# First batch of an attention, gated and expert kernel: decay as a TensorE product, a fixed mask, normalisation on GpSimd, and three gated products begun early

## The edit

For the 8 heads of batch 0 only: the cumulative sum times 8 is split once into three parts (high, middle, rest). Two DMAs per head bring its three rows into a left operand (three part rows, three rows of -1 or 1) and a right operand, and each score chunk gets a third pass with six rows that adds 8 (cum of the key's row taken off that of the query's) in the float32 sum. As written, the left operand is the buffer's first half and the right its second. The decay tile holds only the mask (0, and a large negative value above the diagonal), set once. GpSimd no longer makes the decay of these heads; it normalises units 0, 2 and 3, and VectorE unit 1, where ScalarE had units 0 and 3 and VectorE 1 and 2. The low part of k moves from GpSimd to VectorE. After the last head of the batch alone, three of the gated layer's first four products are begun with three of their four slices of 128 rows (27 matmuls), placed between the last head's items. Several lags change, and the weights' high and low parts are cut at another item.

```diff
-ON_SCALAR, ON_SCALAR_LATER = (0, 3), (2,)
+ON_POOL, ON_SCALAR_LATER = (0, 2, 3), (2,)
...
+LAST_ALONE = "T2p A0 T3p S0 S1 A1 P0p A2 P1p S2"
+EARLY = [(0, 0), (0, 1), (1, 0)]
+EARLY_KT = KT - 1
...
-    return items + items_of("T2p T3p " + NEXT_ORDER, NH)
+    return items + items_of(LAST_ALONE, NH)
...
-LAG = {"exp": (2, 1), "turned_hi": (0, 0), "x_hi": (0, 0), "tanh": (0, 0), "qk_hi": (0, 2),
-       "v_hi": (2, 1), "g_hi": (0, 1), "gated_hi": (2, 2), "bias": (0, 0),
+LAG = {"exp": (3, 1), "turned_hi": (1, 0), "x_hi": (1, 0), "tanh": (0, 0), "qk_hi": (1, 2),
+       "v_hi": (3, 1), "g_hi": (0, 1), "gated_hi": (2, 2), "bias": (0, 0),
        "turned_lo": (0, 1), "x_lo": (0, 1), "add": (0, 1), "norm": (2, 2), "k_lo": (0, 1),
-       "silu": (1, 1), "value": (1, 1), "gated_lo": (2, 3), "norm_scalar": (3, 3), "decay": (3, 1),
-       "q_lo": (0, 1), "v_lo": (2, 2), "g_lo": (1, 1)}
+       "silu": (1, 1), "value": (1, 1), "gated_lo": (2, 3), "norm_scalar": (3, 3), "norm_pool": (2, 2), "decay": (2, 1),
+       "q_lo": (0, 1), "v_lo": (2, 2), "g_lo": (3, 1)}
...
-                return (0, 0, a - 2) if (kind, b) == ("T", 1) and 2 <= a < GP + 2 else None
+                return (0, 0, a - 2) if (kind, b) == ("S", 3) and 2 <= a < GP + 2 else None
...
+            def load_rows(j):
+
+                if j == 0:
+                    sp.wait_ge(s_one, 4)
+                    sp.wait_ge(s_clo, 1)
+                need(sp, s_score, NU * (j - 1))
+                row = CPART[j:j + 1, :, :].bitcast(F32)
+                sp.dma_start(CROW[j % 2][0:3, 0, :].bitcast(F32), row).then_inc(s_row[j % 2], 16)
+                sp.dma_start(CROW[j % 2][3:6, 1, :].bitcast(F32), row).then_inc(s_row[j % 2], 16)
...
+            pool.memset(DEC[:], 0.0).then_inc(s_maskz, 1)
+            pool.wait_ge(s_maskz, 1)
+            for t in range(NT):
+                r = ROWS[t]
+                diag = DEC[0:r, POS[t] + KEYS[t] - r:POS[t] + KEYS[t]]
+                pool.affine_select(out=diag, in_=diag, compare_op=ALU.is_ge, fill=INV_SCALE * MASKED,
+                                   base=0, pattern=[[-1, r]], channel_multiplier=1).then_inc(s_mask, 1)
...
+            def norm_pool(i, j, u):
+
+                par = j % 2
+                pool.wait_ge(s_rec, heads(i, j, NU, u + 1))
+                for t in UNITS[u]:
+                    r = ROWS[t]
+                    p = PRB[0:r, POS[t]:POS[t] + KEYS[t]]
+                    last = pool.tensor_scalar(p, p, PREC[0:r, par, t:t + 1], None, ALU.mult)
+                last.then_inc(s_normp, 1)
...
             def work(i, lag, kind, a, b):
-                if kind == "S" and head_exists(i, a + 1) and behind(i, lag, "decay"):
+                if kind == "S" and head_exists(i, a + 1) and not alone_scores(i, a + 1) and behind(i, lag, "decay"):
                     decay(i, a + 1, b)
...
-                if (kind, b) == ("S", 3) and head_exists(i, a + 1) and behind(i, lag, "k_lo"):
+                if (kind, b) == ("S", 3) and head_exists(i, a + 1) and not first_batch(i) and behind(i, lag, "k_lo"):
                     pool.wait_ge(s_qlo, heads(i, a + 1, 1, 1))
                     k_lo(pool, i, a + 1)
...
             act.activation(CUM[:], FG[:], ACT.Ln).then_inc(s_ln, 1)
+            act.wait_ge(s_cum, 1)
+            act.activation(CPART[:, 0, :], CUM[:], ACT.Copy, scale=INV_SCALE).then_inc(s_chi, 1)
+            act.wait_ge(s_cres, 1)
+            act.activation(CPART[:, 1, :], CRES[:], ACT.Copy).then_inc(s_cmid, 1)
...
+            dve.wait_ge(s_chi, 1)
+            dve.scalar_tensor_tensor(out=CRES[:], in0=CUM[:], scalar=INV_SCALE, in1=CPART[:, 0, :].bitcast(F32),
+                                     op0=ALU.mult, op1=ALU.subtract).then_inc(s_cres, 1)
+            dve.wait_ge(s_cmid, 1)
+            dve.tensor_tensor(CPART[:, 2, :], CRES[:], CPART[:, 1, :].bitcast(F32), ALU.subtract).then_inc(s_clo, 1)
...
+                if (kind, b) == ("S", 3) and first_batch(i) and behind(i, lag, "k_lo"):
+                    k_lo(dve, i, a + 1)
...
-                        last = three(PS[0:r, off + a:off + a + n],
-                                     [(QKS[:, w, PARTS * t:PARTS * t + r], k) for w in (0, 2)], True, True)
+                        passes = [(QKS[:, w, PARTS * t:PARTS * t + r], k) for w in (0, 2)]
+                        if alone_scores(i, j):
+                            passes.append((CROW[j % 2][:, 0, PARTS * t:PARTS * t + r], CROW[j % 2][:, 1, a:a + n]))
+                        last = three(PS[0:r, off + a:off + a + n], passes, True, True)
...
+            def gated_early(m):
+
+                f, kind = EARLY[m]
+                pe.wait_ge(s_bias, heads(-1, NH - 1, NU, min(m + 3, NU)))
+                pe.wait_ge(s_xl, 2 * (2 * EARLY_KT))
+                pe.wait_ge(s_glo, groups(0, 0, GP, GVP))
+                passes = []
+                for k in range(EARLY_KT):
+                    hi, lo = g_weights(0, kind, k, f)
+                    xh, xl = x_place_kt(0, 0, XH, k), x_place_kt(0, 0, XL, k)
+                    passes += [(hi, xh), (hi, xl), (lo, xh)]
+                three(bank(RING + 2 * f + kind, GC), passes, True, False)
```

More of the change, by code:

```diff
@@ L254, in build @@
         ONES = at("ones_row", O_H + 8 * SEQ, [HEADS, SEQ], F32)
+        CPART = at("cum_parts", O_X, [HEADS, 3, SEQ], F32R)
+        CRES = at("cum_rest", O_X + 12 * SEQ, [HEADS, SEQ], F32)
+        CROW = [at(f"cum_rows{i}", O_X + (16 + 8 * i) * SEQ, [6, 2, SEQ], F32R) for i in range(2)]
         TCH, TRAW, TLO = [], [], []
@@ L333, in build @@
         s_const = sem("constants_set"); s_clip = sem("forget_clipped"); s_ln = sem("log_taken")
-        s_cum = sem("cum_done"); s_nck = sem("neg_cum_done"); s_nckd = sem("neg_cum_in_dram")
+        s_cum = sem("cum_done"); s_nck = sem("neg_cum_done"); s_chi = sem("cum_hi_done"); s_cmid = sem("cum_mid_done");
+        s_cres = sem("cum_rest_done"); s_clo = sem("cum_lo_done"); s_mask = sem("mask_set"); s_maskz = sem("mask_zeroed"); s_one = sem("ones_rows_set")
+        s_row = [sem("cum_rows_loaded0"), sem("cum_rows_loaded1")]; s_nckd = sem("neg_cum_in_dram")
         s_cqt = sem("cum_turned"); s_cq = sem("cum_col_done"); s_idz = sem("ident_zeroed"); s_seen = sem("wait_seen"); s_vz = sem("v_tail_zeroed")
@@ L341, in build @@
         s_score = sem("scores_done"); s_bias = sem("scores_biased"); s_exp = sem("exp_done")
-        s_den = sem("den_done"); s_rec = sem("rec_done"); s_norm = sem("probs_normed"); s_norma = sem("probs_normed_scalar")
+        s_den = sem("den_done"); s_rec = sem("rec_done"); s_norm = sem("probs_normed"); s_norma = sem("probs_normed_scalar"); s_normp = sem("probs_normed_pool")
         s_pt = sem("probs_turned"); s_pth = sem("probs_t_hi_done"); s_ptl = sem("probs_t_lo_done")
@@ L443, in alone_scores, with normed_by @@
             return first_batch(i) and j < NH
[L445 to L451, removed]
+        def normed_by(i, j, u):
+            if alone_scores(i, j):
+                return "pool" if u in ON_POOL else "vector"
+            return "scalar" if u in ON_SCALAR_LATER else "vector"
         def normed(i, j, u):
-            mine = [x for x in range(NU) if on_scalar(i, j, x) == on_scalar(i, j, u)]
-            first = len(ON_SCALAR) if on_scalar(i, j, u) else NU - len(ON_SCALAR)
+            by = normed_by(i, j, u)
+            mine = [x for x in range(NU) if normed_by(i, j, x) == by]
+            first = len([x for x in range(NU) if normed_by(-1, 0, x) == by])
             if alone_scores(i, j):
@@ L460, in normed, with q_lo @@
             return first * NH + len(mine) * (heads(i, j, 1, 0) - NH) + mine.index(u) + 1
+        def q_lo(eng, i, j):
+            eng.wait_ge(s_qkhi, heads(i, j, 1, 1))
+            eng.tensor_tensor(QKS[:, 2, :], QKRAW[:, 0, :], QKS[:, 0, :].bitcast(F32), ALU.subtract).then_inc(s_qlo, 1)
         def k_lo(eng, i, j):
@@ L597, in load_v @@
                     "a p d -> p (a d)")).then_inc(s_v, 16)
+            def load_rows(j):
[6 more added lines that the diff above has]
+                sp.dma_start(CROW[j % 2][3:6, 1, :].bitcast(F32), row).then_inc(s_row[j % 2], 16)
             def load_cum(i, j):
                 h = heads(i, j, 1, 0)
-                need(sp, s_dsum, heads(i, j, NU, -NU))
+                need(sp, s_dsum, heads(i, j, NU, -NU) - NU * NH)
                 sp.dma_start(NCB[j % 2][:], nck_dram[bass.ds(h, 1), :].to_broadcast([PARTS, SEQ]))\
@@ L628, in _ @@
             sp.dma_start(WRAW[:], w_route).then_inc(s_wr, 16)
+            load_rows(0)
+            load_rows(1)
             sp.wait_ge(s_nck, 1)
@@ L631, in _ @@
             sp.wait_ge(s_nckd, 16)
-            load_cum(-1, 0)
-            load_cum(-1, 1)
             def work(i, lag, kind, a, b):
@@ L648, in work @@
                         load_qk(i, a + 1)
-                    if head_exists(i, a + 2):
+                    if alone_scores(i, a) and 1 <= a < NH - 1:
+                        load_rows(a + 1)
```

(50 more changed lines are left out.)

## The computation

```python
# q, k, v: (4, 8, 576, 64); f: (4, 8, 576) in 0.8 .. 1.0
scores = scale * np.matmul(q, k.transpose(0, 1, 3, 2))            # scale = 1/8
cum = np.cumsum(np.log(np.clip(f, 0.0001, 1.0)), axis=-1)
decay = cum[:, :, :, None] - cum[:, :, None, :]
scores = np.where(causal, -1000000000.0, scores + decay)
scores = scores - np.max(scores, axis=-1, keepdims=True)
attn = np.exp(scores)
attn = attn / (np.sum(attn, axis=-1, keepdims=True) + 1e-09)
x = np.matmul(attn, v)                                            # then (2304, 512)
# gated layer, 512 -> 1536 -> 512
g = x @ w_gate
x = (g * (1.0 / (1.0 + np.exp(-g))) * (x @ w_val)) @ w_out
# routing: softmax-like P over 8 experts, 8 rounds of row and column scaling
for e in range(8):
    out += P[:, e:e + 1] * (np.maximum(x @ w1[e], 0.0) @ w2[e])   # 512 -> 1024 -> 512
```

## Where the time went without the edit

| | before |
|---|---|
| median of 3 runs | 2216.1 us (2215.62 to 2217.46) |
| the profiled execution's own time | 2220.8 us |
| its span in the profile | 2219.0 us |
| TensorE busy (matmul) | 2171.2 us, 98% |
| VectorE busy | 1635.3 us, 74% |
| ScalarE busy | 997.7 us, 45% |
| GpSimd busy | 1235.3 us, 56% |
| granted clock of TensorE over the span | 0.991 |

### Its profile

The page is one execution under the profiler, slowest core; times in us unless marked ns, Lnnn a source line. Parts: engine busy times, 40 slices in busy tenths (PEclk is TensorE's granted clock), DMA queues, the critical chain, the costliest instruction groups (busy, mean ns, idle before and its releaser), DMA issues.

```text
span 2219.0 us, 34468 instructions
## 1 busy us (share of the span) xinstructions
PE 2171.2 (98%) x12402; PEld 2001.3 (90%) x12402; DVE 1635.3 (74%) x3318; ACT 997.7 (45%) x1932; POOL 1235.3 (56%) x1008
## 2 busy tenths in 40 slices
PE   5799999999999999999999999999999999999999
PEld 4699999999999898989999898999989899998998
DVE  6678878778766788777776777777777776767776
ACT  6766666666543334333343333333343333333332
POOL 6867777777545445445456544545456454544543
PEclk9799999999999999999999999999999999999999
DMA  5333333333320122222222322222222322222221
GB/s 147 94 98 114 111 113 110 112 111 109 117 67 29 58 67 67 67 67 73 70 67 67 95 67 68 74 68 67 67 67 67 98 73 67 67 67 67 69 73 60
DMA packets 142010, 178.56 MB, mean 80 GB/s; under 512 B 10448, under 2 KB 112848, under 8 KB 138768
## 3 DMA queue, kind: packets, MB, share of 16 engines
q1 hardware_dynamic: 141840, 176.36, 26.4%
HBM read 171.53 MB, written 4.79 MB: 79 GB/s over the span
## 4 chain that ended last, share of the span: by engine, by line
PE 66%; DVE 0%; issue 0%; ACT 0%; DVEq 0%
PE psum L1377 35%; PE psum L1523 31%; DVE col_stat L1229 0%; PE psum L1569 0%; DVE hidden_lo L1292 0%; DVE col_stat L1225 0%; DVE acc L1317 0%; DVE acc L1310 0%; DVE u L1279 0%; ACT hidden_hi L977 0%; DVE z L1287 0%; DVE z L1283 0%; DVE route_p L1232 0%; DVE col_stat L1222 0%; DVE col_stat L1227 0%
## 5 line engine op out<-in xcount | busy, mean ns | idle before, releaser
L751 POOL TENSOR_TENSOR w_pieces_lo<-w_pieces,w_pieces_hi 128x768 fp32r<-128x768 f32 x192 | 408.7, 2129 | 431.1 <-DVE w_pieces L1197 431.1
L1317 DVE SCALAR_TENSOR_TENSOR acc<-psum,route_p,acc 128x512 f32<-128x512 f32 x516 | 371.4, 747 | 156.1 <-PE psum L1377 156.1
L1523 PE MATMUL psum<-x_pieces_hi,w_pieces_hi 128*128 128x384 f32 x1344 | 451.6, 336 | 0.0
L1523 PE MATMUL psum<-x_pieces_hi,w_pieces_lo 128*128 128x384 f32 x1344 | 451.0, 336 | 0.0
L1377 PE MATMUL psum<-u_hi,hidden_lo 128*128 128x512 f32 x1152 | 450.2, 391 | 0.0
L1377 PE MATMUL psum<-u_hi,hidden_hi 128*128 128x512 f32 x1152 | 449.3, 390 | 0.8 <-DVE acc L1310 0.8
L1377 PE MATMUL psum<-u_lo,hidden_hi 128*128 128x512 f32 x1152 | 450.0, 391 | 0.0
L756 POOL TENSOR_TENSOR u_lo<-u_raw,u_hi 128x1024 fp32r<-128x1024 f32 x96 | 231.1, 2407 | 238.4 <-ACT u_hi L901 238.4
L1292 DVE SCALAR_TENSOR_TENSOR hidden_lo<-z,hidden_hi 128x384 fp32r<-128x384 f32 x288 | 284.2, 987 | 12.1
L1377 PEld LDWEIGHTS psum<-u_hi,hidden_hi 128*128 128x128 f32 x1152 | 216.3, 188 | 46.9 <-DVE acc L1310 1.8
L1377 PEld LDWEIGHTS psum<-u_hi,hidden_lo 128*128 128x128 f32 x1152 | 216.2, 188 | 45.4
(11 more groups left out here) (140 smaller groups left out, 4205.7 us busy)
## 6 DMA issues: line engine op xcount, KB each, us to landing
w_pieces<-w_expert SPq DMA_DIRECT2D x192, 256.0 KB, 3.2
u_raw<-w_expert SPq DMA_DIRECT2D x96, 512.0 KB, 3.6
g_raw<-w_gated SPq DMA_DIRECT2D x24, 1024.0 KB, 5.0
qk_raw<-qk SPq DMA_DIRECT2D x64, 288.0 KB, 4.3
g_raw<-w_gated SPq DMA_DIRECT2D x24, 512.0 KB, 3.6
neg_cum_rows<-neg_cum SPq DMA_DIRECT2D x32, 288.0 KB, 4.4
out<-acc SPq DMA_DIRECT2D x18, 256.0 KB, 2.0
v_raw<-v_main SPq DMA_DIRECT2D x32, 128.0 KB, 3.0
```

The source lines that it names most:

```text
L751: pool.tensor_tensor(WL[n % 2][:, a:b, :], WR[n % 2][:, a:b, :], WH[n % 2][:, a - A22:b - A22, :].bitcast(F32), ALU.subtract).then_inc(s_w ...
L1317: dve.scalar_tensor_tensor(out=acc, in0=y, scalar=p, in1=acc, op0=ALU.mult, op1=ALU.add)\
L1523: last = pe.matmul(bank(a, TH), u, v, start=m < 4 and i == 0, stop=i == len(passes) - 1, skip_group_check=True)
```

## Timing with the edit

Run time went up by 1.4%.

| | before | after |
|---|---|---|
| median | 2216.2 us (2215.62 to 2217.46, 4 runs) | 2248.47 us (2243.27 to 2250.38, 4 runs) |
| ratio to before | | 1.0142, 95% interval 1.013 to 1.0154 |
| span of the profiled execution | 2219.0 us | 2248.6 us |
| granted clock over the span | 0.991 | 0.981 |

The account below looks back on a forecast made before the run. VectorE, TensorE and the chain through a head were to set the pace, at about 10 us a head. Savings of 8 (heads), 1.5 (start) and 2.5 (end) made 12 us: 2204 us, between 2194 and 2215.

Parts of the forecast that it names:

- The step that failed first: Scores of the first batch's heads: TensorE's third pass adds half of about 3.4 us, 1.7 us a head.
- The step that failed next: First batch's heads: GpSimd and ScalarE no longer set the pace; about 10 us instead of 11, saving 8 us.
- 0.59 us from the decay sums: GpSimd's normalisation in the first batch's heads: four tiles at about 0.59 us each, 2.4 us a head.
- The start: Kernel start: loses a memory round trip and first decay, gains a splitting chain and DMA; 1 to 2 us saved.
- The early gated products: 98 to 106 us: 27 early matmuls fill perhaps 2 to 3 us of TensorE's 3.9 us idle.
- the step held: After the first 111 us: TensorE is never idle, so earlier losses or gains reach the end nearly whole.
- The strongest way to slower that was named: First batch: third pass paid fully at low clock (14 us), waits only move, giving back 10 us: 2220 us.

## Looking back

### Why the prediction was wrong

The forecast was 2204 us, 12 us faster; the kernel took 2248.5 us, 32 us slower and far outside the range of 2194 to 2215.

**Main cause: matmuls with six contracted rows stand between matmuls with 128, and TensorE loses time at every change.** The change added one six-row matmul after each of six score chunks per head, in eight heads, so twelve changes a head. With nothing altered but the third pass padded to 128 rows by zeros, the kernel took 2229.1 us, 19.4 us less; with the six-row passes of neighbouring chunks side by side, half the changes and the same matmuls, 2234.8 us, 13.7 us less; and the kernel before, with the same number of six-row matmuls of zeros added and nothing else, took 2242.6 us, 26.7 us more (changes and columns together). The 32 us are so made up of about 19.4 us for the changes of row count, 7.4 us for the rest of the third pass (2229.1 us with the padded pass, 2221.7 with none) and 5.7 us for the rest of the change. For a chunk of 512 columns, at the same low clock, the third pass took 0.72 us to the next start with six rows and 0.43 us with 128, and the two passes ahead of it 1.15 and 0.85 us: some 0.3 us a change. The Trainium skill's page "TensorEngine Tiling (Array Packing)", section "Key Properties", says that changing the tiling mode drains TensorE. The trace agrees in that TensorE stops at each change, 0.3 us at the lower clock; that a matmul with six contracted rows counts as another mode than one with 128 is my reading, and no run shows the reason for the stop.

**The step that failed first: the third pass was priced by columns, as half of two passes, 1.7 us a head.** It measured 4.3 us in the first head (7.9 us for eighteen matmuls, 3.65 for twelve), as the sum had no term for the changes of row count. The columns were sized about rightly (the 1.86 us that the price was scaled from are two units, of 384 and 512 columns, and not one): at the low clock the padded chunks of a head take 3.66 us (the first four) and 1.44 us (the last two), 5.1 us, about 1.5 more than 3.65. The same chunks with six rows take 5.65 and 2.14 us, so 2.7 us a head is the changes alone. Over eight heads that is 21.6 us, near the 19.4 us that padding saved, but the nearness is partly luck: without the stops the clock rose as well, and TensorE's waits for GpSimd's probabilities grew from 4.7 to 18.7 us. These parts were not separated. The columns cost less in the end, 7.4 us instead of some 12: in part of the heads they run at the higher clock (0.11 us for the pass over 128 columns instead of 0.21). Which share that explains is open.

**The step that failed next: that a head would take about 10 us because GpSimd and ScalarE had been the busiest engines.** A head had been read as 11 us; it took 11.6. The load of the two did fall, from 10.3 and 10.7 us in 12 us to 7.3 and 7.5, and to 8.6 and 8.1 without the third pass; but without any third pass the heads still came 11.75 us apart. Before, TensorE waited 13.1 us for the low part of k and 6.6 us for ScalarE's normalised probabilities; without the third pass it waited 19.6 us for GpSimd's normalised probabilities, as long as for both together. One tile of these takes GpSimd 1.20 us; I had taken 0.59 us from the decay sums, and ScalarE had taken 0.58. Yet GpSimd's slowness alone is not the limit either: with the normalisation back on ScalarE and VectorE, the padded kernel took 2228.3 us instead of 2229.1, no clear difference, and TensorE waited 19.3 us for VectorE's low parts instead. What a head waits for looks like a chain of dependent steps through several engines (argued from these waits, not shown step by step), and busy shares of 10.7 and 10.3 in 12 us did not show that a lighter engine would shorten it. Which part of that chain (the lags, the order of VectorE's work, or its low part of k) would have to move was not tried.

**The start was to save 1 to 2 us and costs 2.6.** The first scores begin at 13.18 us instead of 10.57: they wait for the DMA of the three rows, which follows a chain of two ScalarE and two VectorE steps. The second head begins at 24.00 us without the third pass, against 19.58 before, and this 4.4 us is nearly as much as the 5.7 us by which that kernel is slower than the one before. The rest of the 4.4 us stands in the first head, where TensorE waits 2.1 us for GpSimd's and 3.7 us for VectorE's normalised probabilities, and before waited 3.8 us for ScalarE's.

**The early gated products were rightly thought a gain, and under-sized:** 2 to 3 us forecast, 4.6 us measured by leaving them out of the padded kernel (2234.8 us). Some of the idle time that they fill is new: GpSimd makes the next batch's decay between the last head's normalisations.

**After the first batch the step held:** TensorE is seldom short of work there (idle 8.0 us of 2016 before, 7.4 after), and what the first batch lost reached the end: the last head's scores begin 29.2 us later and the profiled span is 29.6 us longer. The strongest way to slower that was named, the pass paid in full at the low clock, had the right engine and 2220 us, but not the changes of row count. No variant tried came under the kernel before; the nearest, at 2221.7 us, left the decay out.

The clock followed: padding alone raised it. In 66 to 90 us TensorE is granted 0.79 of its clock before, 0.74 with the padded pass, and 0.64 and 0.56 (its two halves) after. A matmul of the probabilities by v's 320 columns (second and third pass) took 319 ns on average before, 309 with the padded pass and 468 after, in 42 to 98 us. How much of the loss is stops and how much slower clock was not separated. TensorE reads as busy for 10.6 to 12.0 of 12 us in each such stretch from 42 to 90 us, so the busy share does not tell a stopped pipeline from a working one.

### What to carry to other kernels

Price a small extra matmul by what stands beside it, not by its columns: between six and 128 contracted rows, each change cost TensorE about 0.3 us at the lower clock; pad the operands to the neighbours' rows, or put the odd ones side by side. A busy engine need not be the limit of a chain of steps: before work is moved off it, read which wait ends last and what the chain would be without it. Take an engine's price for an operation from a row of that operation on that engine.

### What the runs showed of the hardware that was not expected

- A change between six and 128 rows costs TensorE some 0.3 us at the lower clock, and zeros in the operands make no difference to that (0.72 us to the next start for 512 columns, with either). At the higher clock the six-row pass of 128 columns takes 0.25 us to the next start (79.01 to 79.26 us in the kernel before with six-row matmuls) where a padded one takes 0.11 (75.50 to 75.61).
- The kernel before already paid for such a change where the last row tile, of 64 rows, is transposed. Its five matmuls of 64 rows and 64 columns start 0.11 us apart, but the last one is followed only after 0.24 us (23.18 to 23.42), and the 128-row score matmul of 384 columns behind it takes 0.49 us to the next start, where the one after takes 0.32: again 0.3 us at the lower clock, once a head. So not only six rows bring it.
- GpSimd multiplied 128x512 elements by a column in 1.56 us, in place, but made the decay of the same shape, an addition and a multiplication into another tile, in 0.69 us. Why was not tried.
- VectorE's low part of k and GpSimd's low part of q now start nearly together, and the one that starts second takes longer. The first two lines are from the kernel after, the last two from the padded one:

```profile
69.30 0.76 DVE L481 TENSOR_TENSOR qk_split<-qk_raw,qk_split 64x576 fp32r<-64x576 f32 x1 [0.32 <-ACT qk_split L911]
69.35 1.98 POOL L475 TENSOR_TENSOR qk_split<-qk_raw,qk_split 128x576 fp32r<-128x576 f32 x1 [4.85 <-ACT qk_split L911]
...
73.14 1.42 POOL L475 TENSOR_TENSOR qk_split<-qk_raw,qk_split 128x576 fp32r<-128x576 f32 x1 [3.10 <-ACT qk_split L914]
73.16 2.01 DVE L481 TENSOR_TENSOR qk_split<-qk_raw,qk_split 64x576 fp32r<-64x576 f32 x1
```

  The first keeps its time (0.76 us, and 1.42 where GpSimd took 1.43 before the change), the second lasts nearly as long as both. In the padded kernel TensorE waited for the low part of k, 0.8 to 0.9 us, in just the four heads where GpSimd had started first. The Trainium skill's page "SBUF — State Buffer", section "SBUF: two separate sides", says that VectorE, with two inputs in SBUF, and GpSimd, reading SBUF, share a port pair, and that whichever starts first holds it for the whole instruction while the other is blocked; the trace agrees.
- The granted clock of the profile reads 1.00 from 30 to 42 us after the change, while products over 320 columns (from 37.8 us on) take 0.47 us each, as in 54 to 66 us, where it reads 0.50; at 145 us, where it reads 1.00 again, they take 0.31 us. In the first 42 us of this kernel the durations of like matmuls tell the clock, and the column does not.
